# wf's stores moved from ScalarE to SyncE and later, own tiles for the first block's sums, and wf split one granule at a time

## What was changed

Three parts. (1) ScalarE no longer issues wf's eight stores after its copies; SyncE issues them as two, at the head of round 9 of 12, and the staging tiles of the first seven become one tile. (2) The three sums that the first block's items need get tiles of their own, so that VectorE makes the four differences after rounds 6 to 9, not in round 10 and behind it. (3) wf_raw has three buffers, its first three granules are loaded at once, and one granule is split in each of quads 2 to 5 of the last block, where two were split in each of quads 4 and 5; the first h granules move from quad 6 to 5 and 6.

```diff
-        wf_stage = [tile(f"wf_stage{i}", 43008 + 2048 * i, [D]) for i in range(7)]
-        wf_stage.append(tile("wf_stage7", 100352, [D]))
+        wf_stage, wf_last = tile("wf_stage", 43008, [7, D]), tile("wf_last", 100352, [D])
...
+        t1_first = [tile(f"t1_first{i}", 102400 + 3072 * i, [2, HALF]) for i in range(3)]
...
-        wf_raw = [tile(f"wf_raw{i}", R + 78848 + 4096 * i, [2 * D]) for i in range(2)]
+        wf_raw = [tile(f"wf_raw{i}", R + 78848 + 4096 * i, [2 * D]) for i in range(3)]
...
-                 t1_bufs[0], t1_bufs[1], t1_bufs[2], h_set, [None, temp1], temp1[:, 2], ALU.mult)
+                 *[[t1_first[i]] + [t1_bufs[i]] * 3 for i in range(3)], h_set, [None, temp1], temp1[:, 2], ALU.mult)
...
             for i in range(ROUNDS):
                 cb = i % CHUNKS
                 turn = 5 * (i // CHUNKS) + cb
+                if i == ROUNDS - 3:
+                    sp.wait_ge(wf_copied, K1)
+                    sp.dma_start(wf_dram[:, 0:7], wf_stage[:, :, :]).then_inc(wf_stored, 16)
+                    sp.dma_start(wf_dram[:, 7], wf_last[:, :]).then_inc(wf_stored, 16)
                 if i + 3 < ROUNDS:
...
-                if k >= 2:
-                    sp.wait_ge(wf_split, k - 1)
-                sp.dma_start(wf_raw[k % 2][:, :], wf_dram[:, 2 * k:2 * k + 2, :]).then_inc(wf_loaded[k % 2], 16)
+                if k >= 3:
+                    sp.wait_ge(wf_split, k - 2)
+                sp.dma_start(wf_raw[k % 3][:, :], wf_dram[:, 2 * k:2 * k + 2, :]).then_inc(wf_loaded[k % 3], 16)
...
             sp.wait_ge(up1.items_ready, PRODUCTS * 4)
-            load_wf(0)
-            load_wf(1)
+            for k in range(3):
+                load_wf(k)
             store_results(up1, 12, h_dram)
+            load_wf(3)
             store_results(up1, 13, h_dram)
             sp.wait_ge(up1.product, up1.done[8 * 3 + 3, 6])
             for g in range(4):
                 load_h(g)
-            load_wf(2)
-            load_wf(3)
...
             for i in range(K1):
                 act.wait_ge(fold_tile, i + 1)
-                copy(wf_stage[i][:, :], bank[i][:, :]).then_inc(wf_copied, 1)
-            for i in range(K1):
-                act.wait_ge(wf_copied, i + 1)
-                act.dma_start(wf_dram[:, i], wf_stage[i][:, :]).then_inc(wf_stored, 16)
+                copy(wf_stage[:, i] if i < 7 else wf_last[:, :], bank[i][:, :]).then_inc(wf_copied, 1)
...
-                if b == 3 and 4 <= place < 6:
-                    if place == 4:
-                        act.wait_ge(up1.product, up1.done[8 * 3 + 3, 6])
-                    split_wf(2 * (place - 4))
-                    split_wf(2 * (place - 4) + 1)
-                if b == 3 and place == 6:
-                    split_h(0)
-                    split_h(1)
+                if b == 3 and 2 <= place < 6:
+
+                    act.wait_ge(up1.product, up1.done[8 * 3 + place - 2, 6])
+                    split_wf(place - 2)
+                if b == 3 and 5 <= place < 7:
+                    split_h(place - 5)
...
             for i in range(ROUNDS - 1):
-                if i == ROUNDS - 2:
-                    difference(up1, 0, 0)
                 mask(i + 1)
...
-                if i == ROUNDS - 2:
-                    difference(up1, 0, 1)
-                    difference(up1, 0, 2)
                 new_state(i)
+                if CHUNKS <= i < CHUNKS + 4:
+                    difference(up1, 0, i - CHUNKS)
             low_item(up1, 0, 0)
             low_item(up1, 0, 1)
             low_item(up1, 0, 2)
-            difference(up1, 0, 3)
             low_item(up1, 0, 3)
...
-                if b == 3 and 4 <= place < 6:
-                    low_wf(2 * (place - 4))
-                    low_wf(2 * (place - 4) + 1)
-                if b == 3 and place == 6:
-                    low_h(0)
-                    low_h(1)
+                if b == 3 and 2 <= place < 6:
+                    low_wf(place - 2)
+                if b == 3 and 5 <= place < 7:
+                    low_h(place - 5)
```

More of the change, by code:

```diff
@@ L88 @@
     raw: list
-    t2: object
-    t3: object
-    t4: object
+    t2: list
+    t3: list
+    t4: list
     results: list
@@ L242, in build @@
         sums_made, piece_hi_done, piece_split = sem("sums_made"), sem("piece_hi_done"), sem("piece_split")
-        wf_loaded = [sem(f"wf_loaded{i}") for i in range(2)]
+        wf_loaded = [sem(f"wf_loaded{i}") for i in range(3)]
         wf_hi_done, wf_split = sem("wf_hi_done"), sem("wf_split")
@@ L280, in build @@
                  [chunk_views(x01[:, 0])] + [chunk_views(x01[:, 1])] * 3,
-                 t1_bufs[0], t1_bufs[1], t1_bufs[2], h_set, [None, temp1], temp1[:, 2], ALU.mult)
+                 *[[t1_first[i]] + [t1_bufs[i]] * 3 for i in range(3)], h_set, [None, temp1], temp1[:, 2], ALU.mult)
         up2 = up(2, 3, 3, 8, ((6, 7, 0), (1, 2, 3)), xs2_hi, xs2_lo, [block_views(x2_raw)] * BATCH,
-                 t2_bufs[0], t2_bufs[1], t2_bufs[0], h2_set, [None, temp2[0], temp2[1]], v_temp2, ALU.max)
+                 *[[t2_bufs[i]] * BATCH for i in (0, 1, 0)], h2_set, [None, temp2[0], temp2[1]], v_temp2, ALU.max)
         def item_raw(u, b, n):
@@ L289, in item_raw @@
             if n == 1:
-                return as_runs(u.t2, u)
+                return as_runs(u.t2[b], u)
             if n == 2:
@@ L295, in item_raw @@
             if n == 4:
-                return as_runs(u.t3, u)
+                return as_runs(u.t3[b], u)
             if n == 5:
-                return as_runs(u.t4, u)
+                return as_runs(u.t4[b], u)
             return u.raw[b][1, 1]
@@ L465, in _ @@
             sp.wait_ge(up1.items_ready, PRODUCTS)
-            sp.wait_ge(wf_stored, 16 * K1)
+            sp.wait_ge(wf_stored, 32)
             for p in (6, 7):
@@ L941, in split_wf @@
             def split_wf(k):
-                act.wait_ge(wf_loaded[k % 2], 16 * (k // 2 + 1))
-                copy(wf_hi[:, 2 * k:2 * k + 2], wf_raw[k % 2][:, :].rearrange("p (k c) -> p k c", k=2))\
+                act.wait_ge(wf_loaded[k % 3], 16 * (k // 3 + 1))
+                copy(wf_hi[:, 2 * k:2 * k + 2], wf_raw[k % 3][:, :].rearrange("p (k c) -> p k c", k=2))\
                     .then_inc(wf_hi_done, 1)
@@ L949, in _ @@
                     if place == 1:
-                        act.wait_ge(wf_stored, 16 * K1)
+                        act.wait_ge(wf_stored, 32)
                     for k in range(2 * PRODUCTS):
@@ L1146, in difference @@
                         dve.wait_ge(x_loaded, 16 * (b - 1))
-                    op = nc.vector.tensor_tensor(as_runs(u.t3, u), raw[1, 1], raw[0, 1], ALU.subtract)
+                    op = nc.vector.tensor_tensor(as_runs(u.t3[b], u), raw[1, 1], raw[0, 1], ALU.subtract)
                 elif k == 1:
@@ L1152, in difference @@
                     dve.wait_ge(u.t_made, 4 * b + 2)
-                    op = nc.vector.tensor_tensor(as_runs(u.t2, u), raw[1, 1], raw[0, 1], ALU.subtract)
+                    op = nc.vector.tensor_tensor(as_runs(u.t2[b], u), raw[1, 1], raw[0, 1], ALU.subtract)
                 else:
@@ L1157, in difference @@
                         dve.wait_ge(u.items_ready, PRODUCTS * b + 2)
-                    op = nc.vector.tensor_tensor(as_runs(u.t4, u), raw[1, 0], as_runs(u.t2, u), ALU.subtract)
+                    op = nc.vector.tensor_tensor(as_runs(u.t4[b], u), raw[1, 0], as_runs(u.t2[b], u), ALU.subtract)
                 op.then_inc(u.t_made, 1)
@@ L1251, in low_wf @@
                 dve.wait_ge(wf_hi_done, k + 1)
-                minus(wf_lo[:, 2 * k:2 * k + 2], wf_raw[k % 2][:, :].rearrange("p (k c) -> p k c", k=2),
+                minus(wf_lo[:, 2 * k:2 * k + 2], wf_raw[k % 3][:, :].rearrange("p (k c) -> p k c", k=2),
                       wf_hi[:, 2 * k:2 * k + 2]).then_inc(wf_split, 1)
```

## The program it belongs to

```python
for t in range(S):
    state = gamma[None, :, None, None] * state + np.einsum('bhd,bhe->bhde', k[:, :, t], v[:, :, t])
    y[:, :, t] = scale * np.einsum('bhd,bhde->bhe', q[:, :, t], state)
...
a = x @ w1
b = x @ w2
h = a * b @ w3
return (h @ w_out).astype(np.float32)
...
h = np.maximum(np.maximum(x @ w1, x @ w2), x @ w3)
return (h @ w_out).astype(np.float32)
```

## Where the time went without the edit

| what | value |
|---|---|
| median of three runs | 864.77 us (863.92 to 865.41) |
| profiled execution, its own time | 863.52 us |
| its span | 861.7 us |
| TensorE matmul busy (PE) | 843.2 us, 98% |
| VectorE busy (DVE) | 518.5 us, 60% |
| ScalarE busy (ACT) | 259.4 us, 30% |
| GpSimd busy (POOL) | 36.4 us, 4% |
| share of PE in the chain that ended last | 92% |
| PE wait at the start for DVE fold_lo | 5.4 us, 1 wait |
| sum of PE's waits in L682 for ACT kt_sb L864 | 3.9 us, 2 waits |

### One profiled run, no edit

One profiled execution on the slowest core, in us unless ns is written; L12 is line 12 of the kernel. 1 busy time (PEld: TensorE's weight loads), 2 busy tenths in 40 slices (PEclk: granted clock), 3 DMA queues, 4 the chain that ended last, 5 costly groups with the idle time before them and its releaser, 6 DMA issues.

```text
span 861.7 us, 13888 instructions
## 1 busy us (share of the span) xinstructions
PE 843.2 (98%) x5656; PEld 810.2 (94%) x5656; DVE 518.5 (60%) x929; ACT 259.4 (30%) x512; POOL 36.4 (4%) x34
## 2 busy tenths in 40 slices
PE   7989989999999999999999999999999999999998
PEld 5879979999999999899999999999999999988886
DVE  4849676884675665646664545775675685652220
ACT  4546552230121211234653410220120121123331
POOL 0026440000000000000000000000000000000000
PEclk9999999999999999999999999999999999999999
DMA  9659973113121133266655231131131131435531
GB/s 371 275 185 375 351 275 104 37 70 115 74 110 70 41 108 132 79 215 207 205 185 171 118 111 37 37 110 38 37 110 38 37 110 38 147 127 173 171 125 64
DMA packets 48510, 115.97 MB, mean 135 GB/s; under 512 B 3904, under 2 KB 28480, under 8 KB 46528
## 3 DMA queue, kind: packets, MB, share of 16 engines
q1 hardware_dynamic: 47296, 113.01, 37.1%
q10 hardware_dynamic: 1152, 2.10, 0.7%
HBM read 75.24 MB, written 39.85 MB: 134 GB/s over the span
## 4 chain that ended last, share of the span: by engine, by line
PE 92%; DVE 3%; DMA 2%; issue 1%; ACT 1%; ACTq 1%; SPq 0%; DVEq 0%
PE bank L594 29%; PE bank L595 29%; PE bank L596 29%; PE bank L628 2%; PE bank L664 2%; PE bank L682 1%; DMA kt_sb<-qkv 1%; DVE xs_lo L1059 1%; PE bank L649 1%; DMA wf_raw<-wf_scratch 1%; DVE wf_lo L1059 1%; ACTq L854 1%; DVE temp L1170 0%; ACT kt_sb L864 0%; DVE h_set L1170 0%
## 5 line engine op out<-in xcount | busy, mean ns | idle before, releaser
L594 PE MATMUL bank<-xs_hi,m_hi 128*128 128x384 f32 x504 | 168.6, 335 | 0.9 <-DVE h_set L1170 0.9
L596 PE MATMUL bank<-xs_hi,m_lo 128*128 128x384 f32 x504 | 168.4, 334 | 0.0
L595 PE MATMUL bank<-xs_lo,m_hi 128*128 128x384 f32 x504 | 168.4, 334 | 0.0
L594 PE MATMUL bank<-xs_hi,w_hi 128*128 128x384 f32 x448 | 150.0, 335 | 2.1 <-DVE h_set L1170 1.2
L595 PE MATMUL bank<-xs_lo,w_hi 128*128 128x384 f32 x448 | 149.7, 334 | 0.0
L596 PE MATMUL bank<-xs_hi,w_lo 128*128 128x384 f32 x448 | 149.7, 334 | 0.0
L1170 DVE TENSOR_TENSOR temp<-temp,bank 128x384 f32<-128x384 f32 x152 | 83.4, 552 | 68.5 <-PE bank L596 68.4
L1170 DVE TENSOR_TENSOR h_set<-h_set,bank 128x384 f32<-128x384 f32 x140 | 77.4, 553 | 64.2 <-PE bank L596 58.6
L594 PEld LDWEIGHTS bank<-xs_hi,m_hi 128*128 128x128 f32 x504 | 94.6, 188 | 1.9 <-DVE xs_lo L1059 1.7
L595 PEld LDWEIGHTS bank<-xs_lo,m_hi 128*128 128x128 f32 x504 | 94.6, 188 | 0.0
L596 PEld LDWEIGHTS bank<-xs_hi,m_lo 128*128 128x128 f32 x504 | 94.6, 188 | 0.0
(11 more groups left out here) (78 smaller groups left out, 1190.5 us busy)
## 6 DMA issues: line engine op xcount, KB each, us to landing
h_scratch<-h_set SPq DMA_DIRECT2D x56, 384.0 KB, 2.9
h_raw<-h_scratch SPq DMA_DIRECT2D x32, 384.0 KB, 3.6
h_raw<-h_scratch SPq DMA_DIRECT2D x8, 1152.0 KB, 6.2
k_sb<-qkv SPq DMA_DIRECT2D x12, 512.0 KB, 6.5
q_sb<-qkv SPq DMA_DIRECT2D x12, 512.0 KB, 7.2
v_sb<-qkv SPq DMA_DIRECT2D x12, 512.0 KB, 6.0
x_scratch<-x_out SPq DMA_DIRECT2D x8, 768.0 KB, 5.2
x_raw<-x_scratch SPq DMA_DIRECT2D x4, 1536.0 KB, 7.4
```

What stands on the lines that cost most here:

```text
L594: nc.tensor.matmul(dst, w_hi, v_hi, start=first, stop=False, skip_group_check=True)
L595: nc.tensor.matmul(dst, w_hi, v_lo, start=False, stop=False, skip_group_check=True)
L596: return nc.tensor.matmul(dst, w_lo, v_hi, start=False, stop=last, skip_group_check=True)
```

## On the chip

Run time went down by 0.51%.

The changed kernel takes 859.61 us (859.45 to 860.28, 4 runs) against 865.09 us (863.92 to 865.87) for the kernel before, run beside it: ratio 0.9949, 95% interval 0.9932 to 0.9966. By the medians that is 5.5 us less. The ratio is an estimate of its own and not the quotient of the medians; by it the gain is 4.4 us (2.9 to 5.9). The executions of one kernel spread by 0.8 and 2 us here, and by 2 to 7 us in the later runs.

What follows compares the result with a forecast made beforehand. TensorE was taken as the bound, 843.2 of 861.7 us busy. Terms 3.6 + 1.6 + 0.9 + 2.1 = 8.2 us were an upper bound; 4 for attention and 2 for the wf split gave 6: 858.8 us, range 856.6 to 862.4.

Steps and rivals of the forecast that it cites:

- The wf split: Last block of the first up-projection: two TensorE waits of 0.93 and 1.21 us should go, 2.1 us, taken as 2.
- The start of attention: TensorE's 3.62 us wait for ScalarE's k decay should go, 3.6 us, and 1.6 us lost to the clock come back.
- The end of attention: Up to the last v load: 2.1 MB of stores, about 5.6 us, pass ahead; attention gains 4 to 5 us, not 6.
- attention's 6: Attention's gain before the limit by full DMA: 3.6 wait, 1.6 clock and 0.9 last-round wait; 4 was taken.
- its case on the other side: Stores delay the last k and v tiles by 5.6 us, nothing gained earlier, clock falls: about 868.0 us; slower given 0.05.
- The first block's sums: Last round of attention: sums moved to rounds 6 to 9 should take about 0.9 us off TensorE's 2.16 us wait.

## Afterwards

### Why the prediction was right, and where it was not

The forecast was 858.8 us, a gain of 6: 4 from attention and 2 from the split of wf. Measured were 859.61 us and 5.5 by the medians, 4.4 by the estimated ratio of all runs. **The main cause of the gain is that TensorE was rid of waits in two places that lay on its path: the wait for ScalarE at the start of attention, 4.5 us in the trace, of which a new wait at the end of attention took back most (3.9 us), and the two waits at the wf split, 2.6 to 3.0 us, which were kept.**

*The wf split, forecast 2.1 of waits and booked as 2: right, a little small.* The time behind the up-projection's first product was 734.0 us before, 734.1 with only the split put back in pairs, and 734.2 with only the stores moved; it was 731.4 and 731.2 in two executions of the changed kernel, and 731.2 to 731.3 in three variants of it that kept the new split. That is 2.6 to 3.0 us. Most of the excess over 0.93 + 1.21 is what a wait costs beyond its bracket. These are TensorE's rows around the two waits in the kernel before (start, duration):

```profile
349.17 0.34 PE L596 MATMUL bank<-xs_hi,w_lo 128*128 128x384 f32 x1
350.44 0.44 PE L594 MATMUL bank<-xs_hi,w_hi 128*128 128x384 f32 x1 [0.93 <-ACT h_set L817]
350.72 0.33 PE L595 MATMUL bank<-xs_lo,w_hi 128*128 128x384 f32 x1
...
354.56 0.34 PE L596 MATMUL bank<-xs_hi,w_lo 128*128 128x384 f32 x1
356.10 0.44 PE L594 MATMUL bank<-xs_hi,w_hi 128*128 128x384 f32 x1 [1.21 <-DVE h_set L1170]
356.38 0.33 PE L595 MATMUL bank<-xs_lo,w_hi 128*128 128x384 f32 x1
```

In a full stream starts lie 0.17 us apart. Around the first wait they lie 1.27 and 0.28 apart, 1.21 us lost; around the second 1.54 and 0.28, 1.48 us lost; together 2.69. In a stream of overlapping matmuls a wait costs its start-to-start gap less the usual 0.17, and what the next start adds; here that is more than its bracket says.

*The start of attention, forecast 3.6 of wait and 1.6 of clock: right.* In the trace the state's first use came 4.5 us earlier, about the 5.2 less a new wait of 0.84 us for a k tile. With the stores back on ScalarE the wait was there again, 4.65 us, with a granted clock of 0.50 over the 4 us in which it ended; without them there the clock stayed at 1.00. Issue time was what it cost: eight stores held ScalarE's queue for 5.20 us while the trace counts no busy time for them.

*The end of attention: the step that failed.* The prediction saw that the stores' 2.1 MB would pass ahead of the last v load. But it held that the bytes up to that load are the same wherever the stores stand, took the tile's landing as unchanged and some 3 to 4 us before it was needed, and so took only 2 us off attention's 6. The bytes from 54 to 122 us were the same, 24.2 MB before and after. The landing was not: the tile was issued 3.4 us earlier than before, took 11.2 us from issue to landing instead of 5.5, because the stores stood ahead of it, and landed 2.3 us later, while TensorE came to it earlier. So the tile, not TensorE, set the end: TensorE waited 2.45 us, then ran 3.46 us at a low clock on work of 1.97, together 3.9 us. In the two profiled executions this left 0.6 us of the 4.5 (1.0 counted from the scores right behind the fold of w3 and w_out), and in a second profile of the changed kernel 1.5 counted so. Over all runs the stores moved alone gave 1.9 us by the medians and 3.0 by the ratio (1.6 to 4.6). That the place was the cause and not the amount is shown by the same stores one round later, behind that load: no wait, full clock, first product at 122.59 us, and 855.63 us in all, 4.0 us under the changed kernel's 859.61 and 3.1 under the 858.73 of its second measurement (ratios to the kernel before 0.9896 against 0.9949 and 0.9925; the interval overlaps that of the second, not of the first). A delay by the stores with a low clock behind it stood in the prediction only as its case on the other side, and only with nothing gained earlier; it should have asked when the load behind them would land.

*The first block's sums, forecast 0.9: the wait shrank, the time did not.* The last round's first wait fell from 2.16 to 1.26 us, but the v tile came later still. That the sums did it is not shown: with only the stores moved, and the sums where they had been, this wait was 1.26 us as well; with the sums late again in the changed kernel it was 1.92. With the sums late again in the changed kernel, the ratio to the kernel before was 0.9928 against 0.9949 and 0.9925 for the changed kernel itself, and the first product started at 124.63 us against 127.10 and 125.37. What these sums are worth with the stores behind the v load was not tried.

So the total came so close in part by luck, by two errors of opposite sign: 0.7 us too little for the split, and too much for attention in most of the estimates. The gain less the split's 2.7 us leaves 2.8 us for attention by the medians and 1.7 by the ratio, 3.4 and 3.8 in the second measurement, for a forecast 4. The first product started at 127.10 and 125.37 us in two executions of the changed kernel; 1.15 us of that was there already at the scores right behind the fold, and the rest stays open.

### What to carry to other kernels

A store that nobody waits for can still cost time through a load behind it in its queue that somebody waits for, here 3 to 4 us; look for the last load of a stage and try the store behind it. Where DMA is full, as here, a gain on an engine can end at the next tile that comes in late, so follow the engine that was made faster to its next transfer. And an engine that issues DMAs shows as idle in the busy shares while its own work stands behind them.

### What the runs showed of the hardware

TensorE's granted clock fell in the longer waits or soon behind them, and the work then ran at the lower of its two levels, 1.2 instead of 2.4 GHz, for part of the stretch. Waits of 3.62 and 4.65 us had 0.60 and 0.50 from 62 to 66 us, around or just behind the start of the work that had waited; the waits for v of 2.45 and 2.60 us had 0.72 and 0.76 over the 6 us from 122 on. Behind v waits of 1.13, 1.49 and 1.84 us the same 32 matmuls took 1.97 us, as at full clock. So the longer waits for v cost about one and a half times their length (2.45 + 1.49 and 2.60 + 1.35 us). The two with the low clock are the two profiles of the changed kernel, the three without it are of kernels that lack one or two of its parts, one profile each; whether the parts or the execution decide this is not shown. The Trainium skill, "TensorE: Matmul & The Clock Gate", Part 1, says that the array's clock is gated by how busy the engine has lately been, with half rate as the default state. The falls behind the longer waits agree with the first; no run here shows the second.

Moving the stores from ScalarE's queue to SyncE's did not make DMA faster or slower: 357 and 356 GB/s over the same 68 us. The Trainium skill, "DMA: Bandwidth & Descriptors", section "Issuing engines are not separate DMA queues", says that all issuing engines feed the same DMA engines and that spreading issues saves only sequencer time, usually a small thing beside the transfer. The first half agrees with these numbers, and so does the second for one store: 0.60 us to issue against 9.0 us to landing (medians of the eight). But eight together held a busy engine's sequencer for 5.20 us, and that became a wait of 3.62 us for TensorE. Issue time also differed with the place: the same large store took 2.82 us to issue at 109 us and 0.52 us one round later, with DMA full at both (shares 1.02 and 1.06); what sets it stays open.
